# Part of each down product set between the next tile's transposes, rounded products first in the last FFN unit, and more identity transposes at the start

## The edit

The down product of a tile is cut: its last two of eight blocks of the hidden width (`part=range(2, KE // 2)` of the second half) are issued behind the first four hidden transposes of the next tile, the second four transposes behind them. The last tile's down product goes to bank 6. VectorE makes the first half of `h_lo` of the next tile before it weighs the tile. `last_product` replaces `x2_product` in the last FFN unit: for the first two groups of 128 tokens the two passes that read `g_hi` are issued before the wait for `g_lo`. The identity transposes at the start go from 20 and 10 to 25 and 20, and 14 more stand behind the first two score products. The table entries of tile 2 are read behind `up` of tile 1.

```diff
--- before.py
+++ after.py
@@ -1042,12 +1042,11 @@
                 nc.vector.tensor_scalar(h_nat[:, FE_HALF:FE], ps[:, bank, :], 0.0, None, ALU.max)\
                     .then_inc(he_done[1], 1)
 
-            def hidden_lo(i, bank=3):
-                for c in range(2):
-                    dve.wait_ge(ht_hi_done[c], i + 1)
-                    nc.vector.tensor_tensor(h_lo[:, c * FE_HALF:(c + 1) * FE_HALF], ps[:, bank + c, :],
-                                            h_hi[:, c * FE_HALF:(c + 1) * FE_HALF].bitcast(f32), ALU.subtract)\
-                        .then_inc(ht_done[c], 1)
+            def hidden_lo(i, c, bank=3):
+                dve.wait_ge(ht_hi_done[c], i + 1)
+                nc.vector.tensor_tensor(h_lo[:, c * FE_HALF:(c + 1) * FE_HALF], ps[:, bank + c, :],
+                                        h_hi[:, c * FE_HALF:(c + 1) * FE_HALF].bitcast(f32), ALU.subtract)\
+                    .then_inc(ht_done[c], 1)
 
             def early_w1_rest(j):
                 kd, c = j // 2, j % 2
@@ -1145,7 +1144,8 @@
             nc.vector.tensor_reduce(tab_f[:, T_TILES:T_TILES + 1], blocks[:, :], AX.X, ALU.add)
             nc.vector.tensor_reduce(tab_f[:, T_EXPERTS:T_EXPERTS + 1], counted[:, :], AX.X, ALU.add)
             chain(nc.vector.tensor_tensor(by_pair[:, :, :], precedes[:, :, :], row(counted[:, :]), ALU.mult))
-            hidden_lo(0, 0)
+            for c in range(2):
+                hidden_lo(0, c, 0)
             chain(nc.vector.tensor_reduce(order[:, :], by_pair[:, :, :], AX.X, ALU.add))
             chain(nc.vector.tensor_tensor(in_tile[:, :, :], in_tile[:, :, :], row_t(order[:, :]), ALU.mult))
             nc.vector.tensor_scalar(tab_f[:, T_LAST:T_LAST + 1], tab_f[:, T_TILES:T_TILES + 1], -1.0, None, ALU.add)
@@ -1184,14 +1184,14 @@
             w1_parts = (w1_sb, w1_raw, w1_hi_done, w1_split)
             w2_parts = (w2_sb, w2_raw, w2_hi_done, w2_split)
 
-            def weigh(i):
+            def weigh(i, bank=5):
 
                 column = entry(dve, T_COL + i, E * NU - 1)
                 dve.wait_ge(ye_ready, i + 1)
                 if late(i):
 
                     dve.wait_ge(out_stored, 16 * i)
-                nc.vector.tensor_scalar(y_sb[:, :], ps[:, 5, :], slot_coefs[:, bass.ds(column, 1)], None, ALU.mult)\
+                nc.vector.tensor_scalar(y_sb[:, :], ps[:, bank, :], slot_coefs[:, bass.ds(column, 1)], None, ALU.mult)\
                     .then_inc(ye_done, 1)
 
             for j in range(KE):
@@ -1220,8 +1220,9 @@
                 if not isinstance(i, int) or i > 0:
                     relu_half(i + 1)
                     rows_lo(i + 2, rows_bank(i + 2))
+                hidden_lo(i + 1, 0)
                 weigh(i)
-                hidden_lo(i + 1)
+                hidden_lo(i + 1, 1)
                 if isinstance(i, int) and i == 0:
                     for j in range(KE):
                         second_w2_rest(j)
@@ -1235,7 +1236,7 @@
             for i in range(4, NU - 1):
                 tile(i)
             if_more_tiles(dve, tiles, tile, NU - 1)
-            weigh(last_tile)
+            weigh(last_tile, 6)
 
         @block.scalar
         def _(act):
@@ -1606,12 +1607,13 @@
                     nc.tensor.transpose(ps[:, 6, 0:P], ident[:, :], ident[:, :])
 
             pe.wait_ge(ident_ready, 1)
-            keep_busy(20)
+            keep_busy(25)
             pe.wait_ge(hash_ready, 1)
             hash_bits(0)
-            keep_busy(10)
+            keep_busy(20)
             scores(0)
             scores(1)
+            keep_busy(14)
             for h in range(NH):
                 for t in range(NT):
                     g = NT * h + t
@@ -1656,6 +1658,21 @@
                                          kd == 0, kd == KD - 1)
                 last.then_inc(hidden_ready, 1)
 
+            def last_product(n):
+
+                ft = n % KF
+                for n_ready, parts, tiles in ((g_hi_done, ((g_hi, w_out_hi), (g_hi, w_out_lo)), range(0, 2)),
+                                              (g_ready, ((g_lo, w_out_hi),), range(0, 2)),
+                                              (g_ready, ((g_hi, w_out_hi), (g_hi, w_out_lo), (g_lo, w_out_hi)),
+                                               range(2, CT))):
+                    pe.wait_ge(n_ready, n + 1)
+                    for tt in tiles:
+                        for g, w in parts:
+                            last = nc.tensor.matmul(ps[:, 4 + tt, :], g[:, n % 2, tt * P:(tt + 1) * P], w[:, ft, :],
+                                                    start=False, stop=g is g_lo)
+                        if g is g_lo:
+                            last.then_inc(ff2_done, 1)
+
             def x2_product(n):
                 c, ft = n // KF, n % KF
                 pe.wait_ge(g_ready, n + 1)
@@ -1778,36 +1795,28 @@
                 for c in range(2):
                     up_half(i, c, slot, k, 1 + c)
 
-            def hidden_transpose(i, bank=3):
-                for c in range(2):
-                    pe.wait_ge(he_done[c], i + 1)
-                    for x in range(KE // 2):
-                        ke = c * (KE // 2) + x
-                        last = nc.tensor.transpose(ps[:, bank + c, x * P:(x + 1) * P], h_nat[:, ke * P:(ke + 1) * P],
-                                                   ident[:, :])
-                    last.then_inc(ht_ready[c], 1)
-
-            def down_half(i, c, slot, k):
+            def hidden_transpose(i, c, bank=3):
+                pe.wait_ge(he_done[c], i + 1)
+                for x in range(KE // 2):
+                    ke = c * (KE // 2) + x
+                    last = nc.tensor.transpose(ps[:, bank + c, x * P:(x + 1) * P], h_nat[:, ke * P:(ke + 1) * P],
+                                               ident[:, :])
+                last.then_inc(ht_ready[c], 1)
+
+            def down_half(i, c, slot, k, bank=5, part=range(KE // 2)):
                 pe.wait_ge(ht_done[c], i + 1)
                 pe.sem_inc(passed_pe, 1)
                 pe.wait_ge(w2_split, PIECES * k + c + 1)
                 pe.sem_inc(passed_pe, 1)
-                for ke in range(c * KE // 2, (c + 1) * KE // 2):
+                for x in part:
+                    ke = c * (KE // 2) + x
                     a = ke * DM
                     rows = slice(ke * P, (ke + 1) * P)
-                    last = split_product(ps[:, 5, :], (h_hi[:, rows], h_lo[:, rows]),
+                    last = split_product(ps[:, bank, :], (h_hi[:, rows], h_lo[:, rows]),
                                          (w2_sb[:, slot + 2, a:a + DM], w2_sb[:, slot, a:a + DM]),
                                          ke == 0, ke == KE - 1)
-                if c == 1:
+                if c == 1 and KE // 2 - 1 in part:
                     last.then_inc(ye_ready, 1)
-
-            def down(i, slot, k):
-
-                if late(i):
-                    pe.wait_ge(ye_done, i)
-                    pe.sem_inc(passed_pe, 1)
-                for c in range(2):
-                    down_half(i, c, slot, k)
 
             def of_tile(i):
                 return entry(pe, T_SLOT + i, 1), entry(pe, T_ORD + i, E - 1)
@@ -1825,7 +1834,10 @@
                 if n == 0:
 
                     pe.wait_ge(result_done, 2 * NH)
-                x2_product(n)
+                if n < NC * KF - 1:
+                    x2_product(n)
+                else:
+                    last_product(n)
             for u in range(EARLY, NU):
                 x2_transpose(u)
             for u in range(EARLY, NU):
@@ -1849,7 +1861,8 @@
             sum_slots(EARLY, NU, slice(0, 1), 2).then_inc(slots_summed, 1)
             up_half(0, 1, 0, 0, 5)
             pe.wait_ge(logits_saved, NU)
-            hidden_transpose(0, 0)
+            for c in range(2):
+                hidden_transpose(0, c, 0)
             pe.wait_ge(coef_parts_ready, 2)
             sum_slots(EARLY, NU, slice(1, 2), 2).then_inc(coefs_summed, 1)
             down_half(0, 0, 0, 0)
@@ -1858,27 +1871,39 @@
 
 
             pe.wait_ge(tables_ready, 1)
-            places = {1: of_tile(1), 2: of_tile(2)}
+            places = {1: of_tile(1)}
             rows_transpose(2, rows_bank(2))
             up(1, *places[1])
+            places[2] = of_tile(2)
             pe.wait_ge(coefs_ready, 1)
             def tile(i):
-                hidden_transpose(i)
+
+                hidden_transpose(i, 0)
+                if not isinstance(i, int) or i > 1:
+                    down_half(i - 1, 1, *places[i - 1], part=range(2, KE // 2))
+                hidden_transpose(i, 1)
                 up(i + 1, *places[i + 1])
                 if i + 2 < MAXT:
                     places[i + 2] = of_tile(i + 2)
                 rows_transpose(i + 2, rows_bank(i + 2))
-                down(i, *places[i])
+                pe.wait_ge(ye_done, i)
+                pe.sem_inc(passed_pe, 1)
+                down_half(i, 0, *places[i])
+                down_half(i, 1, *places[i], part=range(0, 2))
 
```

(10 more changed lines are left out.)

## What the kernel has to compute

```python
def _attn_ref(q, k, v, proj):                      # q, k, v: (2, 8, 768, 64); proj: (64, 6)
    q_bits = (np.einsum('bhsd,dk->bhsk', q, proj) > 0).astype(np.int64)
    k_bits = (np.einsum('bhsd,dk->bhsk', k, proj) > 0).astype(np.int64)
    powers = 2 ** np.arange(n_bits)
    mask = np.sum(q_bits * powers, -1)[:, :, :, None] == np.sum(k_bits * powers, -1)[:, :, None, :]
    scores = np.where(mask, scale * np.matmul(q, k.transpose(0, 1, 3, 2)), -1000000000.0)
    attn = np.exp(scores - np.max(scores, axis=-1, keepdims=True))
    attn = attn / (np.sum(attn, axis=-1, keepdims=True) + 1e-09)
    return np.matmul(attn, v)

def _moe_ref(x, w_in, w_out, s, b):                # x: (1536, 512); w_in: (512, 2048)
    r = np.maximum(x @ w_in, 0.0)
    return (s * (r * r) + b) @ w_out

def _moe2_ref(x, w_gate, w_output_gate, w1, w2):   # 8 experts; w1: (8, 512, 1024); w2: (8, 1024, 512)
    logits = x @ w_gate
    e_idx = np.argmax(logits, axis=1)
    ...                                            # probs: softmax of logits; gate_w: its value at e_idx
    eom = 1.0 / (1.0 + np.exp(-(x @ w_output_gate)))
    for e in range(E):
        mask = e_idx == e
        h = np.maximum(x[mask] @ w1[e], 0.0)
        out[mask] = gate_w[mask, None] * eom[mask, e, None] * (h @ w2[e])
    return out
```

## Baseline

| | |
|---|---|
| time, median of 3 (lowest to highest) | 743.68 us (742.99 to 743.88) |
| profiled execution: its own time / span of its trace | 743.64 us / 741.9 us |
| TensorE matmul (PE) busy | 721.9 us, 97% |
| TensorE weight load (PEld) busy | 621.6 us, 84% |
| VectorE (DVE) busy | 459.3 us, 62% |
| ScalarE (ACT) busy | 341.0 us, 46% |
| GpSimd (POOL) busy | 129.8 us, 17% |
| mean granted TensorE clock | 0.992 |
| start to start of the 128x512 products in the last FFN units | 0.23 us |

### Its profile

One profiled execution on the slowest core, in us unless ns is written; L12 is line 12 of the kernel. 1 busy time (PEld: TensorE's weight loads), 2 busy tenths in 40 slices (PEclk: granted clock), 3 DMA queues, 4 the chain that ended last, 5 costly groups with the idle time before them and its releaser, 6 DMA issues.

```text
span 741.9 us, 11794 instructions
## 1 busy us (share of the span) xinstructions
PE 721.9 (97%) x3922; PEld 621.6 (84%) x3923; DVE 459.3 (62%) x1021; ACT 341.0 (46%) x665; POOL 129.8 (17%) x161
## 2 busy tenths in 40 slices
PE   7899999999999989999999999999999999999995
PEld 6799999999999878888888888888888888888884
DVE  7999999999999854444543434347757722222271
ACT  5887878878788733333312222222465211111150
POOL 4344333443333100000000000000001121211111
PEclk9999999999999999999999999999999999999998
DMA  7455454554544220000300001005062610101010
GB/s 175 117 152 150 133 137 133 155 146 133 141 111 123 97 79 1 1 0 1 114 0 1 1 0 57 1 1 224 18 250 79 254 58 29 58 29 57 29 58 4
DMA packets 36641, 61.37 MB, mean 83 GB/s; under 512 B 6031, under 2 KB 18015, under 8 KB 36576
## 3 DMA queue, kind: packets, MB, share of 16 engines
q1 hardware_dynamic: 33936, 52.80, 24.4%
q0 software_dynamic: 2400, 7.34, 3.0%
q10 hardware_dynamic: 240, 0.39, 0.2%
HBM read 38.18 MB, written 9.96 MB: 65 GB/s over the span
## 4 chain that ended last, share of the span: by engine, by line
PE 91%; DVE 4%; ACT 1%; DMA 1%; SPq 1%; issue 1%; ACTq 0%; POOL 0%; DVEq 0%; POOLq 0%
PE ps L1499 55%; PE ps L1554 9%; PE ps L1569 8%; PE ps L1541 4%; PE ps L1542 4%; PE ps L1583 3%; PE ps L1519 2%; PE ps L1786 2%; PE ps L1703 1%; DVE neg_max L825 1%; PE ps L1757 1%; DVE pt_lo L840 1%; PE ps L1689 1%; DMA kq_lo<-kq_hi 1%; PE ps L1725 1%
## 5 line engine op out<-in xcount | busy, mean ns | idle before, releaser
L1499 PE MATMUL ps<-x_parts,w_in_hi 128*128 128x512 f32 x384 | 118.4, 389 | 0.0
L902 DVE TENSOR_TENSOR g_sb<-g_sb 128x512 f32<-128x512 f32 x48 | 33.2, 692 | 124.3 <-ACT g_sb L1318 124.3
L1254 ACT ACTIVATE probs<-ps,row_bias,row_scale 128x768 f32<-128x768 f32 x96 | 95.3, 993 | 20.4 <-DVE row_bias L831 20.3
L1266 ACT ACTIVATE pt_hi<-ps 128x384 fp32r<-128x384 f32 x192 | 84.4, 491 | 30.4 <-PE ps L1554 28.7
L840 DVE TENSOR_TENSOR pt_lo<-ps,pt_hi 128x384 fp32r<-128x384 f32 x192 | 97.1, 547 | 0.8 <-ACT pt_hi L1266 0.8
L825 DVE TENSOR_REDUCE neg_max<-ps 128x1 f32<-128x768 f32 x96 | 91.5, 953 | 8.3 <-PE ps L1542 7.9
L1318 ACT ACTIVATE g_sb<-ps 128x512 f32<-128x512 f32 x48 | 28.7, 598 | 142.6 <-PE ps L1499 142.6
L1554 PE MATMUL ps<-ident,probs 128*128 128x128 f32 x576 | 83.2, 279 | 2.7 <-DVE pt_lo L840 2.7
L1499 PEld LDWEIGHTS ps<-x_parts,w_in_hi 128*128 128x128 f32 x384 | 72.0, 188 | 14.9
L1554 PEld LDWEIGHTS ps<-ident,probs 128*128 128x128 f32 x576 | 64.3, 140 | 21.2 <-issue 15.1
L1499 PE MATMUL ps<-w_out_hi,g_hi 128*128 128x512 f32 x192 | 77.1, 402 | 1.5 <-DVE g_lo L910 1.5
(11 more groups left out here) (222 smaller groups left out, 1240.6 us busy)
## 6 DMA issues: line engine op xcount, KB each, us to landing
w_in_raw<-in_moe_w_in SPq DMA_DIRECT2D x16, 256.0 KB, 3.1
w_out_raw<-in_moe_w_out SPq DMA_DIRECT2D x16, 256.0 KB, 3.2
early_w<-in_moe_w SPq DMA_DIRECT2D x8, 512.0 KB, 7.3
second_w<-in_moe_w SPq DMA_DIRECT2D x8, 512.0 KB, 6.1
w_raw<-in_moe_w SPq DMA_DIRECT2D x4, 1024.0 KB, 8.5
kq_raw<-in_q SPq DMA_DIRECT2D x16, 192.0 KB, 3.9
v_nat<-in_v SPq DMA_DIRECT2D x16, 192.0 KB, 3.4
x_pairs<-x_pair SPq DMA_DIRECT2D x8, 384.0 KB, 2.4
```

The lines of the kernel that those rows point to most:

```text
L902: nc.vector.tensor_tensor(g_sb[:, m, :], g_sb[:, m, :], g_sb[:, m, :], ALU.mult).then_inc(g_step, 1)
L1254: nc.scalar.activation(probs[:, m, :].rearrange("p (c n) -> p c n", c=2), banks(2 * m, 2), ACT.Exp, bias=row_bias[:, m:m + 1], scale=row_s ...
L1266: nc.scalar.activation(pt_hi[:, c, a * HT:(a + 1) * HT, x * P:(x + 1) * P], ps[:, 4 + a, 0:HALF].rearrange("p (k n) -> p k n", n=P), ACT.C ...
L1499: ins = nc.tensor.matmul(out, stationary[a], moving[b], start=first and (a, b) == passes[0], stop=last and (a, b) == passes[-1])
```

## Measured

New time over old: 0.9981, so close to no change.

| | before | changed |
|---|---|---|
| time, median (lowest to highest) | 744.73 us (742.99 to 745.76, 22 executions) | 743.07 us (742.23 to 744.32, 22 executions) |
| ratio, 95% interval | 1 | 0.9981 (0.9974 to 0.9988), 0.9 to 1.9 us less |
| profiled execution: own time / span | 743.64 / 741.9 us | 742.69 / 740.9 us |
| TensorE busy, mean granted clock | 97%, 0.992 | 98%, 0.996 |

The account below looks back on a forecast made before the run. TensorE, busy 97% of the span, was taken to bound the kernel. The terms 0.3 - 0.8 + 0.2 - 1.5 = -1.8 us took 743.7 to 741.9 us; predicted 741.8 us, 739.4 to 744.0 in 8 of 10 cases.

Parts of the forecast that it names:

- +0.3 us at the start: Start: five more transposes delay the hash products, partly hidden, +0.3 us into the first scores; the other added transposes fit waits.
- -0.8 us in the last FFN unit: Last FFN unit: four rounded products fill TensorE's 0.67 us wait for g_lo and its slow restart, -0.8 us.
- +0.2 us between the tiles: Between tiles: no wait to fill, so no gain; eleven more switches between transposes and products may cost 0.2 us.
- -1.5 us at the last tile: Last tile: six products of the tile before fill the 1.50 us wait for h_lo; first transposes come earlier, -1.5 us.
- within 0.2%: Whole kernel: time within 0.2% of before, chance 0.33; faster by over 0.2% had 0.58, slower 0.09.
- the part that was to bring 1.3 us: New tile order: +0.2 us between the tiles and -1.5 us at the last tile, together a gain of 1.3 us.
- The rival of the prediction: Behind the last FFN unit: low-clock stretch may grow by as much as 0.8 us, ending at 744.5 us; no separate chance.

## Review

### Why the prediction was right in the sum and wrong in half of its terms

The prediction was 1.8 us less, made of +0.3 us at the start, -0.8 us in the last FFN unit, +0.2 us between the tiles and -1.5 us at the last tile. Measured were 1.4 us less (0.9 to 1.9 us): ratio 0.9981 (0.9974 to 0.9988), with medians of 743.07 and 744.73 us. That the sum came out was in good part luck. The one term whose mechanism and size the traces bear out is the last FFN unit, 0.73 us of the 1.4 us. The forecast of 741.8 us started from 743.68 us for the kernel before, the median of three executions; the time of 743.07 us is 1.3 us above it. The gain of 0.19% lies just inside "within 0.2%", to which the prediction gave 0.33, with an interval that reaches to both sides of that line.

**Last FFN unit: -0.8 us predicted, -0.73 us measured, and the main cause that is shown.** The wait of 0.67 us for the low part g_lo and the slow restart behind it were to be filled by four products that need only the rounded part. With the old form of the unit the FFN lasts 281.64 to 281.68 us in four kernels, with the new one 280.91 to 280.95 us in five: 0.73 us. With this unit put back alone the kernel lay at 0.9994 of before (0.9984 to 1.0004), 1 us behind the changed kernel by the medians of the ratios, with intervals that meet.

**Last tile: -1.5 us predicted, -0.5 us measured.** The step that failed is that six products moved behind the first transposes fill TensorE's wait of 1.50 us for h_lo and cost nothing where they are taken away. They did fill it (about 0.2 us are left), but they had stood in front of something else. Between a tile's last product and the last tile's transposes lie the branches that end the loop over tiles. Before, the twelve products of the second half of the down product stood ahead of them and no gap showed; with six, 0.53 to 0.68 us of idle time appeared in four traces, ended by nothing that the profile shows. The data were there: the two halves of h_nat were written by 719.5 and 722.5 us, the transposes start at 725.55 us. With nine ahead (three products moved instead of six) the gap was gone, and the wait for h_lo was back with 0.77 us, so that the two kernels end alike (spans 740.8 and 740.9 us). From the last product of the tile before to the very last, the kernel before took 8.11 us; in the changed one it is 8.97 us with six products (1.36 us at 0.227 us each) more in it, 7.61 us without them: 0.50 us gained. The Trainium skill ("Runtime: NRT & Kernel Launch", section "Instruction fetch mechanics") says that a taken branch to a page that has not been fetched stalls the engine for the fetch. The place of the idle time agrees, but no run here shows such a stall: the DMA queues of the changed kernel carry a packet of instructions that begins between 723.0 and 723.5 us and the next that begins between 726.5 and 727.0 us, none in the idle time itself.

**Between the tiles: +0.2 us predicted, +0.5 us measured.** The change from transposes to products and back costs 0.02 us a tile as the hidden transposes show (eight tiles from 615 to 714 us take 98.83 us against 98.66 us), about 0.2 us in all. But 0.3 us fall at one place, in front of the fourth tile's transposes (a step of 12.60 us where 12.29 us stood), where TensorE's sequencer reads registers for the last tiles, now six instead of four. With those loads moved to the middle of the tile before, the idle time moved with them and grew to 1.65 us, so it belongs to the loads. It does not hang on the shorter run of products ahead: with nine instead of six it stayed at 0.24 us. Whether the two more loads alone make it was not tried. From the first row transposes of the expert layer to the last product ahead of the last tile the changed kernel lost 0.50 us, and at the last tile it won 0.50 us. The expert layer behind its first products lasts 173.22 us before and 173.20 us changed, 173.21 us with the tile order put back: the part that was to bring 1.3 us brought nothing that the traces show.

**Start: +0.3 us predicted, +0.1 us by the spans and +0.9 us by the times measured, for the new start alone.** The step that held in one trace of six is that five more transposes delay the hash products and through them the scores. In the changed kernel's trace the hash products start 0.12 us later and the third score product 0.05 us earlier, since the first transposes speed up within the row, and the hash products wait for data either way; three more traces are like it. In a fifth the hash products start at 6.62 us with no wait, 0.04 us of delay at the third score product, and in a sixth all twenty-five transposes kept the slow pace of 0.22 us, the hash products started at 6.92 us with no wait, and the third score product came 0.45 us later than before. When TensorE reaches its quick pace differs from one execution to the next, and the prediction had one number for it. Two things were not seen. First, from the third score product to the first FFN product the kernels with the new start take 253.0 to 253.5 us, in the kernel before it took 252.8 us: a DMA that TensorE waits for is issued in 0.74 to 1.25 us instead of 0.53 us, in every kernel with the new start and in none with the old, and an instruction packet that came at 25 to 27 us now begins at 20 to 21 us, just ahead of it. That the packet delays the issue fits: the issue is the longer the longer the packet takes, in all six, and with the old start another issue is slow where the packet lands in two traces (1.22 and 1.57 us instead of 0.60 us). It was not tried by itself. Second, the filled waits take out a matter of chance: with the old start 8 of 62 executions have a mean clock of 0.990 or 0.991, with the new one none of 67. In a trace with the old start put back the granted clock of 14 to 18 us was 0.57, 1.2 GHz for most of it, after TensorE had idled 1.9 us, and the way from the third score product to the FFN took 1.6 us longer. With the wait ahead of the scores doubled three of four executions had a mean clock of 0.985 to 0.991 and lost up to 4 us (ratio 1.0045). In the kernel before such executions took 745.4 us, the others 743.9 us, so taking them out saves 0.2 us in the mean (an estimate: 1.5 us in one of eight). By itself the new start made the kernel slower, 1.0012 (1.0002 to 1.0021), though 0.7 us of that lie outside the span that the profiler sees, for a reason that stayed open; the spans differ by 0.1 us in the mean.

**The rival of the prediction** was that the stretch of lowered clock behind the last unit grows and the kernel ends at 744.5 us. The stretch has two lengths, which make the stage behind the FFN 20.6 or 19.8 us, and it has them with either form of the unit. The profiled executions drew the long one before and the short one changed, which is 0.75 us of the 1.0 us between their spans and not the change's.

**What adds up and what does not.** Shown by the traces are -0.73 us (unit), 0.0 us (tiles) and, for the start, +0.2 to +0.7 us from the third score product on in each trace, against -0.2 us in the mean for the clock. Together that is 0.2 to 0.7 us less, and the measured 1.4 us, even the 0.9 us at which its interval ends, are more. The start and the tile order put back, each alone, gave 0.9993 (0.9983 to 1.0002) and 0.9999 (0.9990 to 1.0009), both nearer to before than their traces explain, the second with 0.7 us outside its span. By the mean spans on one chip the old unit, the old start and the old tile order cost 1.2, 1.0 and 0.8 us (each uncertain by about 0.3 us) against the kernel with three products moved, about 3 us in all, where that kernel is only 1.6 us below before: such differences between single builds hold something that belongs to none of the parts. The clock does not explain the rest either: at the same mean clock of 0.996 the spans are 740.77 us in that kernel (3 executions) and 741.77 us before (11), at 0.994 they are 740.93 us (3) and 742.73 us (9). So at most half of the measured gain is accounted for; where the rest comes from is open. The prediction's sum came out by luck: a term too large by 1 us (the last tile) stands against a gain that it did not have and that is not found.

### What to carry to other kernels

Look at what stands behind a run of products before you shorten it: register loads and branches of the sequencer are in no busy time. Here nine products ahead of the branches hid what six left open (0.53 to 0.68 us), while the 0.24 us at the register loads stayed with nine as with six, and moved only when the loads did. A wait of the engine that bounds the kernel can be filled with products that need only the part of their operand that is ready; that gained 0.73 us here, where the wait's row said 0.67 us. A difference of some tenths of a per cent between two profiled executions should be cut into stages and each stage compared over several kernels, since the clock alone moved a stage by 0.75 us from one execution to the next.

### What the runs showed of the hardware

- The issue of one DMA by SyncE took 0.53 us in three kernels and 0.74 to 1.25 us in six whose only common difference is 29 more transposes on TensorE; a packet of instructions began just ahead of it in those six alone.
- The time of an execution exceeds its span by 1.7 to 1.8 us in seven kernels and by 2.4 us in the mean, 1.8 to 2.9 us, in two.
- Behind the last FFN unit the granted clock falls to its lower level in every trace, and the stage lasts 20.56 to 20.68 us in three kernels and 19.75 to 19.84 us in six, whichever form the unit has.
